# Two routing steps of a pipelined scan, moved to other places in their engines' programs

## The edit

The scatter of a group's first two chunks moves on POOL from step n % 4 == 3, after the state decay and the carries, to step n % 4 == 2, right behind the gate. That is in program order ahead of the decay and the carries of the next step. The positions of the group move on DVE within step n % 4 == 2: from behind scale(n + 1), just ahead of rotate(n + 1), to behind second_key(n), ahead of cap and decay_log. Both happen four times, at n = 6, 10, 14 and 18. No operation is added or taken away.

```diff
@@ scan_gpsimd, loop over n @@
-            if n % B == 3 and B < n < NCH - 4:
-                scatter(n // B - 1, 0, 2)
             u = chain_exp(n)
             if u is not None:
                 cosine_log(u)
@@
             if n % B == 2 and 0 <= g < GLAST - 2:
                 gate(g)
+                scatter(g, 0, 2)
@@ scan_vector, loop over n @@
             mask(n, 0)
             second_key(n)
+            if n % B == 2 and B < n < NCH - 2:
+                positions(n // B - 1)
@@
             scale(n + 1)
-            if n % B == 2 and B < n < NCH - 2:
-                positions(n // B - 1)
             if n % 2 == 0:
                 rotate(n + 1)
```

## What the kernel has to compute

```python
for t in range(S):                        # B, H, S, D = 4, 8, 768, 48
    ar, ai = a_re_n[:, :, t, :, None], a_im_n[:, :, t, :, None]
    S_re, S_im = ar * S_re - ai * S_im + kv_t, ar * S_im + ai * S_re
    y[:, :, t] = einsum('bhd,bhde->bhe', q[:, :, t], S_re)
...
logits = x @ w_gate                       # x: 3072 x 384, 8 experts
e_idx = argmax(logits, axis=1)
gate_w = softmax(logits)[arange(N), e_idx]
eom = 1 / (1 + exp(-(x @ w_output_gate)))
for e in range(E):
    mask = e_idx == e
    out[mask] = gate_w[mask, None] * eom[mask, e, None] * (relu(x[mask] @ w1[e]) @ w2[e])
...
h = x @ w_in                              # 384 -> 2048
out = maximum(0.01 * h, h) @ w_out        # 2048 -> 384
```

## Where the time went without the edit

| what | before |
|---|---|
| time, median of 3 runs | 1013.96 us (1013.37 to 1014.68) |
| the profiled execution: its time | 1014.68 us |
| its span | 1012.7 us |
| PE busy over the span | 941.1 us (93%) |
| DVE, ACT, POOL busy over the span | 415.9, 453.9, 505.5 us |
| granted TensorE clock, mean | 0.985 of full |
| PE idle until the positions (L951) let L1178 go | 1.5 us in 4 waits |

### Its profile

How to read it: one execution, slowest core, us unless ns; L and a number is a source line. 1 busy time by engine, 2 the same in 40 slices (tenths; PEclk the granted TensorE clock), 3 DMA queues, 4 the chain that set the end, 5 groups by cost and what they waited for, 6 DMA issues and landing times.

```text
span 1012.7 us, 17328 instructions
## 1 busy us (share of the span) xinstructions
PE 941.1 (93%) x5836; PEld 832.5 (82%) x5837; DVE 415.9 (41%) x742; ACT 453.9 (45%) x772; POOL 505.5 (50%) x429
## 2 busy tenths in 40 slices
PE   1899999999838999999999999999999999999995
PEld 0677778887736999998998989999999999999995
DVE  6698998998844233233232322212112121121110
ACT  7899888897612232232222333333333333333322
POOL 4134565565556568568839943342342433433433
PEclk9999999999978999999999999999999999999998
DMA  4542463430252343343534520010010100000000
GB/s 149 166 134 80 124 214 103 112 110 17 100 171 96 106 163 107 103 163 104 155 114 163 186 57 17 16 39 16 9 39 17 39 16 17 32 1 1 32 1 32
DMA packets 47190, 84.04 MB, mean 83 GB/s; under 512 B 23812, under 2 KB 36376, under 8 KB 44568
## 3 DMA queue, kind: packets, MB, share of 16 engines
q1 hardware_dynamic: 40984, 48.59, 16.0%
q0 software_dynamic: 6144, 34.65, 9.7%
HBM read 65.80 MB, written 17.38 MB: 82 GB/s over the span
## 4 chain that ended last, share of the span: by engine, by line
PE 72%; ACT 10%; issue 6%; DVE 6%; POOL 4%; SPq 1%; DMA 1%; POOLq 0%; DVEq 0%; ACTq 0%
PE bank L2102 20%; PE bank L2115 19%; PE bank L2060 11%; PE bank L2082 10%; POOL wm L1845 3%; PE bank L2070 2%; PE bank L1136 1%; PE bank L1119 1%; PE bank L1138 1%; POOL wm L1843 1%; PE bank L1096 1%; DVE neglog L848 1%; PE bank L1178 1%; PE bank L2036 1%; PE bank L1106 1%
## 5 line engine op out<-in xcount | busy, mean ns | idle before, releaser
L1871 POOL TENSOR_TENSOR act_r<-act_f,act_r 128x512 fp32r<-128x512 f32 x96 | 124.4, 1296 | 260.5 <-ACT act_r L1930 257.8
L2115 PE MATMUL bank<-w_out_r,act_r 128*128 128x384 f32 x1152 | 217.7, 337 | 0.3 <-POOL act_r L1871 0.3
L2102 PE MATMUL bank<-x,w_in_r 128*128 128x512 f32 x864 | 216.7, 395 | 0.0
L2115 PEld LDWEIGHTS bank<-w_out_r,act_r 128*128 128x128 f32 x1152 | 204.8, 188 | 8.8 <-POOL act_r L1871 0.6
L1991 DVE TENSOR_TENSOR act_f<-bank,small 128x512 f32<-128x512 f32 x96 | 66.4, 692 | 292.7 <-ACT small L1927 275.2
L2102 PEld LDWEIGHTS bank<-x,w_in_r 128*128 128x128 f32 x864 | 159.6, 188 | 29.4
L1927 ACT ACTIVATE small<-bank 128x512 f32<-128x512 f32 x96 | 57.4, 598 | 191.5 <-PE bank L2102 191.4
L2060 PE MATMUL bank<-wm,x_tr 128*128 (+1 forms) x522 | 129.1, 401 | 4.0 <-POOL wm L1845 1.7
L2082 PE MATMUL bank<-wm,h_tr 128*128 (+1 forms) x696 | 128.6, 339 | 0.7 <-DVE h_tr L1975 0.7
L2082 PEld LDWEIGHTS bank<-wm,h_tr 128*128 128x128 f32 x696 | 120.1, 188 | 1.0 <-issue 1.0
L2060 PEld LDWEIGHTS bank<-wm,x_tr 128*128 128x128 f32 x522 | 97.6, 191 | 24.8 <-issue 5.0
(11 more groups left out here) (193 smaller groups left out, 1378.1 us busy)
## 6 DMA issues: line engine op xcount, KB each, us to landing
stage<-moe_w POOLq DMA_DIRECT2D x12, 1536.0 KB, 7.0
qkv_in<-in_qkv SPq DMA_DIRECT2D x24, 576.0 KB, 5.5
a_in<-in_a SPq DMA_DIRECT2D x11, 768.0 KB, 5.3
stage<-moe_w SPq DMA_DIRECT2D x4, 1536.0 KB
x_b<-x_sorted SPq DMA_DIRECT2D x30, 193.0 KB
y_sorted<-y_b SPq DMA_DIRECT2D x29, 192.0 KB
xg<-y_sorted SPq DMA_DIRECT2D x24, 192.0 KB, 2.4
stage<-w_out POOLq DMA_DIRECT2D x2, 1536.0 KB, 7.1
```

The source lines that it names most:

```text
L1871: pool.tensor_tensor(a[:, 1, :], act_f[f % 2][:, :], a[:, 0, :].bitcast(F32), ALU.subtract).then_inc(s_gl, 1)
L2102: last = pe.matmul(h_bank[f % 2][:, :], w_in_r[:, wp, t * F2 + f * P:t * F2 + (f + 1) * P], window_part(w, xp)[:, t, :], start=(t == 0 and ...
L2115: last = pe.matmul(o_bank[j][:, 0:W], a[:, ap, j * P:(j + 1) * P], w_out_r[:, wp, f * W:(f + 1) * W], start=(f == 0 and n == 0), stop=(f = ...
```

## Timing with the edit

New time over old: 1.0066, so slower.

The changed kernel took 1019.16 us (median of ten) against 1013.88 us (median of ten; 1012.12 to 1015.19). One of its ten runs took 5277.53 us, in a slow state, and is left out of the ratio and of all that follows. The other nine lay between 1016.35 and 1027.39 us, with a median of 1018.13, and the ratio is 1.0066, 95% interval 1.0037 to 1.0095. So the kernel is slower, by 4.3 us (median of the nine), 5.3 us (median of ten) or 6.7 us (the ratio): about half of the 12 us that were forecast, and inside the range of 1017 to 1035. The runs of before lay within 3.1 us, those nine of the change within 11.0.

What follows compares the result with a forecast made beforehand. The scan's closed loop of DVE, PE and ACT was taken to pass most delays to the end. 4 x (2.4 + 0.9) = 13 us, taken as 12 for some absorption, gave 1026 us, range 1017 to 1035.

Steps and rivals of the forecast that it cites:

- The forecast term of 0.9 us a step: POOL, chunk after each group: scatters ahead of decay and carries start sum_turns near 166.6, adding about 0.9 us.
- 3.0 to 3.8 was forecast: POOL, behind the gate: the moved scatters take 3.0 to 3.8 us before 0.8 of decay and 1.0 of first carry.
- sum_logs starts near 151.4, 3.1 us later: PE, chunk 10: sum_logs waits for neglog, which starts near 149.2 instead of 146.09 behind the moved positions.
- The 2.4 us: PE, each of four groups: the next transposes come some 2.4 us late, as sum_logs starts 3.1 us later.
- two waits: PE behind sum_logs: it gets back 0.4 us of waiting for the positions and about 0.3 us for qr.
- this path grow by 1.0 us: DVE's own path, chunk 10: grows by only 1.0 us, DVE idling until the rank product ends at 147.10.
- The rival of the forecast: Scan: ranks ready early, sum_logs delay absorbed, only PE's waits for positions go; about 1012.4 us; chance of faster 0.06.
- the freed waits: PE: the rival's only remaining effect, its waits for the positions going away, 1.5 us in four waits.

## Looking back

### Why the direction was right and the size about twice too large

The forecast was slower by 12 us, made of two terms for each of four groups: 2.4 us because VectorE's positions (it turns ranks into row numbers) now stand ahead of neglog, the operation whose result PE's sum_logs adds up, and 0.9 us because POOL's two scatters now stand ahead of the carries, which PE's sum_turns needs. The measured median went from 1013.88 to 1019.16 us, 5.3 us more (4.3 us by the median without the one run of 5277.53 us, 6.7 us by the ratio of 1.0066).

**Main cause: POOL's two scatters now stand ahead of the carry that PE waits for.** They wait for the gate rows, take about 2.8 us with their gap (164.89 to 167.64 in chunk 11), and the state decay follows; PE's sum_turns then waits about 1.0 us, in the four steps behind a group. With the scatters moved alone, the kernel took 3.7 us more (ratio 1.0031, 1.0016 to 1.0045), and the four steps together were 3.7 us longer. That it takes both scatters is shown too: with one of them ahead of the carries and the other behind, the time was that of before (ratio 0.9995). The forecast term of 0.9 us a step was right, in part by luck, as two of its parts were off in opposite ways: with the scatters moved alone they took 2.76 us in chunk 11 where 3.0 to 3.8 was forecast, but began 0.8 us after the gate rows were ready, which the forecast left out, and the first carry took 1.32 us where 1.0 was forecast.

**The second cause: half-clock stretches.** Neglog now waits 0.97 us for the ranks, so that PE idles 1.20 us ahead of sum_logs instead of 0.3. In some of these places (chunks 6, 10 and 14 in the profile of the change, 10 and 18 in that of the positions moved alone) the granted clock then falls to its lower level, the matmuls of sum_logs take 2.5 to 2.9 us instead of 1.56, and the step is 1.3 to 1.6 us longer. With the positions moved alone the kernel took 3.2 us more (1.0028, 1.0011 to 1.0045); with five extra matmuls, whose results nobody reads, put into PE's gap, and neglog just as late, it took what it had taken before (0.9999, 0.9986 to 1.0011). The two moves alone thus add up to about the whole (0.31% and 0.28% against 0.66%). In the whole change the same filling left a ratio of 1.0036, so the clock seems to account for about 0.3% there. The intervals of 1.0036 (1.0022 to 1.0051) and 1.0066 (1.0037 to 1.0095) overlap, so this share rests more on the runs lying within 3.8 us of each other, where those of the change lay within 11.0, and on the profile without half clock from 100 to 280 us. The forecast had no clock in it. The Trainium skill, page "TensorE: Matmul & The Clock Gate", section "Part 1: The HAM clock gate", says that idleness brings the array down from 2.4 to 1.2 GHz and that the monitor runs on its own beat, not from the kernel's start. That a fall can follow idle time agrees with the trace (2.93 us for 1.56). The beat might explain why one gap of 1.20 us costs and the next of the same length does not; no run here shows it.

**The term of the forecast that failed: "sum_logs starts near 151.4, 3.1 us later", and so transposes 2.4 us late.** Measured at full clock, in a step of the kernel with only the positions moved: sum_logs 0.87 us later in its step (5.15 against 4.28 us), the transposes no later (9.09 in both), the whole step 11.99 against 12.03 us. Two things were wrong.
- The durations were carried over from the old place. The positions were priced at the 2.0 us of the trace, but 1.5 us of that was the cast held up by a multiply of POOL that ran beside it; in the new place the cast took 0.17 us in place of 1.66. Neglog had been held up by another POOL multiply, and took 0.56 in place of 1.23. With these, 3.1 - 1.5 - 0.7 = 0.9 us, which is what was measured. The hint stood in the profile: four casts of 128x4 elements took 1.66 to 1.67 us there, and a fifth, at 264.56 us, 0.17 us.
- The 2.4 us took the delay of sum_logs, less what PE gets back from two waits (0.4 us for the positions and 0.3 for qr). These two waits did go, but both came from the long cast, and without it DVE's own path became shorter too: qr was ready 7.9 us into the step in place of 9.0, where the forecast had this path grow by 1.0 us. The short cast is worth 0.9 us a step: one step of the kernel with one scatter moved, where the cast by chance began ahead of POOL's multiply, took 11.11 us instead of 12.03. The late neglog costs 0.87 us a step. At full clock the two cancel.

**The rival of the forecast** was that the ranks are ready early, that the delay of sum_logs is absorbed because its results are used later, and that only the freed waits remain, about 1012.4 us. The ranks were not ready (0.97 us of waiting), and the delay was not absorbed but paid for by the short cast: with the positions behind neglog, sum_logs started 0.87 us earlier in the step and the step was 0.88 us shorter. Nor did the freed waits come through as time (12.03 against 11.99 us). It also left out both the scatters and the clock.

**A better place existed.** With the positions one pair of instructions later, behind neglog and ahead of the scaling, the ranks are ready, the cast begins before POOL's multiply and is short, neglog is not late, and PE has no long gap: 1010.55 us, ratio 0.9969 (0.9948 to 0.9989). The gain is 0.9 us in each of four steps of about 12 us.

What stays open: the profiled execution of the change also fell to half clock behind sum_turns of chunks 7 and 11, and the kernel with only the scatters moved did not, with the same wait of 1.0 us; nor did the filled one. In the profile of the change these two steps took 12.78 and 12.71 us, against 11.40 and 11.27 with the scatters moved alone, so the longest runs may pay here as well. That the earlier falls made those later ones possible is a guess that nothing here tests. Nor is it settled which gap brings the clock down and which does not: a gap of 1.55 us late in the scan of the kernel before did not.

### What to carry to other kernels

Before a duration from a trace is moved to another place in the program, look at what ran beside it: a small VectorE instruction that takes many times its shortest may be waiting for a GpSimd instruction beside it, as the cast here was (1.66 us against 0.17), and then costs nothing of the kind where GpSimd is idle. Work moved ahead in an in-order engine must find its input ready: the positions gained 0.9 us a step behind neglog, and ahead of it gained nothing at full clock and lost up to 1.6 us where the clock fell. A change that costs nothing can be a gain and a loss that cancel; a third order of the same instructions tells them apart. And where the matrix engine is near the path, count a new idle gap twice, once as time and once as what it may do to the clock, which the length of the gap alone does not tell; a few extra matmuls in the gap, whose results nobody reads, are the test.

### What the hardware showed that I had not expected

- An idle gap of 1.20 us, in a stretch where PE was otherwise busy, was enough to bring the granted clock to half in two of four places, for some microseconds (the matmuls of sum_logs took 2.93 us instead of 1.56), with only the positions moved. The length of one gap does not decide it: a gap of 1.55 us late in the scan of the kernel before (ahead of the transposes at 267.6 us) was followed by no fall in its profile (1.00 in every stretch of 4 us up to 284 us), nor were the waits of 1.0 us with the scatters moved alone.
- A cast of 128x4 elements on VectorE took 1.66 us beside a GpSimd multiply of 128x768, ending within 0.03 us of it, and 0.17 us where it began 0.11 us ahead of one. VectorE's multiplies that read PSUM took the same with one beside them (0.55 us each, 148.11 to 149.6 us with the positions behind neglog, POOL's multiply from 147.91 to 149.74) and without (0.54 to 0.55 us).
- It goes the other way too: a carry of 1x384 elements on GpSimd took 1.32 us beside a VectorE operation of 128x768 (163.78 to 164.46 us with the scatters moved alone), and 0.98 to 1.00 us in all twenty cases of the kernel before.
- A wait that another engine's semaphore ends can be written down as "issue": PE's 1.00 us ahead of sum_turns was a wait for POOL's carry, as the kernel with one scatter moved showed by taking it away.
